# Second MLP: the old chunk drained one block earlier, four weight splits moved behind blocks 2 to 5

## What was changed

The drain of the old chunk on VectorE (drain_lo when the second MLP begins, drain_out in it) moves from block 2, between the second and third of its operations, to block 1, ahead of its last one. The splits of pieces 12 to 15 on VectorE (new_second) and GpSimd (low_second) move from ahead of blocks 0 to 3 to behind blocks 2 to 5. ScalarE's program, with its own half of the first drain (drain_hi, in block 2), TensorE's and the DMA queue's stay as they are.

```diff
@@ gpsimd
             for f in range(FT):
-                if f < MLAG:
-                    low_second(FT - MLAG + f)
                 rational_step(0, f, first=True)
+                if 2 <= f < MLAG + 2:
+                    low_second(FT - MLAG + f - 2)
@@ vector, rational(c, f, drain)
                 dve.scalar_tensor_tensor(out=p, in0=p, scalar=a_neg[:, 1:2], in1=h, op0=ALU.add,
                                          op1=ALU.mult).then_inc(r_cubic, 1)
-                if f == 2:
-                    drain(c - 1)
                 dve.wait_ge(r_seed, s + 1)
                 dve.scalar_tensor_tensor(out=q, in0=q, scalar=DENOM, in1=r, op0=ALU.add,
                                          op1=ALU.mult).then_inc(r_check, 1)
                 dve.wait_ge(r_cubic, s + 1)
                 dve.scalar_tensor_tensor(out=p, in0=p, scalar=a_neg[:, 0:1], in1=r, op0=ALU.add,
                                          op1=ALU.mult).then_inc(r_prod, 1)
+                if f == 1:
+                    drain(c - 1)
                 dve.wait_ge(r_check, s + 1)
                 dve.wait_ge(r_prod, s + 1)
                 dve.scalar_tensor_tensor(out=q, in0=q, scalar=2.0, in1=p, op0=ALU.subtract,
@@ vector, main loop
             for f in range(FT):
-                if f < MLAG:
-                    new_second(FT - MLAG + f)
                 rational(0, f, drain=lambda c: drain_lo(CHUNKS - 1))
+                if 2 <= f < MLAG + 2:
+                    new_second(FT - MLAG + f - 2)
```

## What the kernel has to compute

```python
def _moe_ref(x, w_in, w_out):
    h = x @ w_in
    g = np.maximum(h, 0.0) + np.log1p(np.exp(-np.abs(h)))
    return (g @ w_out).astype(np.float32)

def _moe2_ref(x, w_in, w_out, a, b):
    h = x @ w_in
    h2 = h * h
    h3 = h2 * h
    P = a[0] + a[1] * h + a[2] * h2 + a[3] * h3
    Q = 1.0 + np.abs(b[0]) * np.abs(h) + np.abs(b[1]) * h2
    g = P / (Q + 1e-06)
    return (g @ w_out).astype(np.float32)
```

## The kernel as it stood

| | before |
|---|---|
| device time, median of three | 835.96 us |
| the profiled execution's own time | 836.55 us |
| its span | 834.8 us |
| granted TensorE clock, mean | 0.995 |
| TensorE busy | 779.1 us (93%) |
| VectorE busy | 556.0 us (67%) |
| ScalarE busy | 492.1 us (59%) |
| GpSimd busy | 332.6 us (40%) |

### One profiled run, no edit

The page is one execution under the profiler, slowest core; times in us unless marked ns, Lnnn a source line. Parts: engine busy times, 40 slices in busy tenths (PEclk is TensorE's granted clock), DMA queues, the critical chain, the costliest instruction groups (busy, mean ns, idle before and its releaser), DMA issues.

```text
span 834.8 us, 13594 instructions
## 1 busy us (share of the span) xinstructions
PE 779.1 (93%) x4369; PEld 673.8 (81%) x4369; DVE 556.0 (67%) x1047; ACT 492.1 (59%) x973; POOL 332.6 (40%) x348
## 2 busy tenths in 40 slices
PE   3798888987989999999999999998999999999997
PEld 1565555665656699999999999997998999999996
DVE  2678878787788575343343345547888888887885
ACT  2676766766767543343343343347776777777774
POOL 1545535445445295000000015665444445454443
PEclk9999999999999999999999999999999999999999
DMA  6375383562743142000000004420001001000101
GB/s 181 70 189 125 81 196 68 145 166 55 187 96 72 61 113 65 1 2 1 0 0 0 0 26 138 126 89 1 1 1 38 1 1 38 0 0 0 38 0 38
DMA packets 24465, 50.26 MB, mean 60 GB/s; under 512 B 3952, under 2 KB 6000, under 8 KB 24432
## 3 DMA queue, kind: packets, MB, share of 16 engines
q1 hardware_dynamic: 24432, 49.86, 23.2%
HBM read 26.25 MB, written 3.15 MB: 35 GB/s over the span
## 4 chain that ended last, share of the span: by engine, by line
PE 72%; DVE 14%; issue 6%; ACT 5%; POOL 1%; DVEq 1%; DMA 0%; ACTq 0%; SPq 0%; POOLq 0%
PE bank_s L1050 27%; PE bank_t L1007 14%; PE bank_o L1007 14%; PE bank_o L936 6%; PE bank_t L922 6%; PE bank_s L909 5%; DVE neg_max L689 3%; DVE el_q L837 2%; DVE q_lo L662 2%; DVE el_q L830 1%; DVE el_p L833 1%; ACT el_r L610 1%; ACT el_r L608 1%; PE bank_t L879 1%; ACT probsT L494 1%
## 5 line engine op out<-in xcount | busy, mean ns | idle before, releaser
L342 POOL TENSOR_SCALAR probs<-probs,row_inv 128x768 f32<-128x768 f32 x96 | 87.8, 915 | 149.5 <-DVE row_inv L702 149.1
L922 PEld LDWEIGHTS bank_t<-ident,probs 128*128 128x128 f32 x576 | 65.1, 143 | 53.8 <-issue 29.7
L483 ACT ACTIVATE probs<-bank_s,neg_max 128x768 f32<-128x768 f32 x96 | 86.3, 899 | 31.6 <-DVE neg_max L689 30.7
L922 PE MATMUL bank_t<-ident,probs 128*128 128x128 f32 x576 | 84.3, 283 | 18.9 <-ACT probsT L494 12.6
L689 DVE TENSOR_REDUCE neg_max<-bank_s 128x1 f32<-128x768 f32 x96 | 91.2, 950 | 14.9 <-PE bank_s L909 12.2
L909 PE MATMUL bank_s<-k_op,q_op 80*128 80x384 f32 (+1 forms) x384 | 95.3, 372 | 4.7 <-DMA k_op<-clT 3.9
L388 POOL TENSOR_TENSOR win_lo<-stage,win_hi 128x512 fp32r<-128x512 f32 x16 | 21.3, 1331 | 191.7 <-DVE win_hi L787 191.7
L408 POOL TENSOR_TENSOR el_q<-el_a,el_v 128x384 f32<-128x384 f32 x64 | 66.9, 1045 | 75.4 <-ACT el_v L589 75.4
L709 DVE COPY probsT<-bank_t 128x384 f32<-128x384 f32 x96 | 53.0, 552 | 53.4 <-PE bank_t L922 53.3
L414 POOL TENSOR_TENSOR g_lo<-el_q,g_hi 128x384 fp32r<-128x384 f32 x64 | 65.3, 1021 | 54.9 <-ACT g_hi L599 54.9
L1007 PE MATMUL bank_o<-x_hi,win_lo 128*128 (+1 forms) x256 | 86.1, 336 | 0.0
(11 more groups left out here) (113 smaller groups left out, 1741.9 us busy)
## 6 DMA issues: line engine op xcount, KB each, us to landing
stage<-in_w SPq DMA_DIRECT2D x32, 256.0 KB, 4.0
stage<-in_m SPq DMA_DIRECT2D x32, 256.0 KB, 2.7
q_op<-q_hi SPq DMA_DIRECT2D x16, 384.0 KB, 4.0
k_op<-k_hi SPq DMA_DIRECT2D x32, 192.0 KB, 4.4
raw_q<-in_qT SPq DMA_DIRECT2D x8, 384.0 KB, 3.3
raw_k<-in_kT SPq DMA_DIRECT2D x8, 384.0 KB, 3.9
v_sb<-in_v SPq DMA_DIRECT2D x16, 192.0 KB, 2.6
q_op<-q_lo SPq DMA_DIRECT2D x16, 192.0 KB, 4.3
```

Source lines behind the costliest of these rows:

```text
L342: pool.tensor_scalar(probs[:, t % 4], probs[:, t % 4], row_inv[:, t % 4:t % 4 + 1], 1.0, ALU.mult, ALU.mult).then_inc(normed, 1)
L483: act.activation(probs[:, t % 4].rearrange("p (i n) -> p i n", i=2), bank_s[:, 2 * (t % 2):2 * (t % 2) + 2, 0:HALF], ACT.Exp, bias=neg_max ...
L922: last = pe.transpose(bank_t[:, i, j * P:(j + 1) * P], probs[:, t % 4, k:k + P], ident[:])
```

## Measured

Change in run time: +0.44%.

| | before | after |
|---|---|---|
| device time, median of 22 and 22 runs | 835.67 us (834.3 to 839.91) | 840.19 us (836.71 to 842.66) |
| ratio after to before | | 1.0044, 95% interval 1.003 to 1.0058 |
| the profiled execution's own time, its span | 836.55, 834.8 us | 837.53, 835.7 us |
| from step 3 of the second MLP to the end of the span | 272.63 us | 275.53 us |
| of this, up to TensorE's last first product | 257.86 us | 257.44 us |

A forecast was written before the change was run, and what follows sets the result against it. The prediction took TensorE to bound the second MLP, a block's first product every 4.20 us. Its terms, -4.3 + 3.5 - 0.6 + 0.3 = -1.1 us, took 835.96 to about 834.9 us, range 831.8 to 838.8.

The forecast's parts named there:

- 5.5 us could be won: Second MLP: 2.6 us gap for x_lo, 1.7 us of low clock after it, 1.2 us at the first output drain.
- the first gap: TensorE's 2.6 us wait for x_lo when the second MLP takes over bank_s; expected to vanish, with its clock loss -4.3 us.
- The three gaps: TensorE waits from the slow piece blocks, now blocks 2 to 5: 0.7 to 1.4 us each, at full clock.
- the 3.5 us of the sum: Cost of the three gaps: three more blocks at 5.6 instead of 4.2 us, less 0.7 us slack.
- two later drains ... may cost 0.3 us between them: Two later output drains, now in front of the block's last VectorE operation: +0.3 us together.
- the wait at the first output drain: TensorE's 1.2 us gap at the first drain of an output chunk, expected to shrink to about 0.6 us: -0.6 us.
- The other side that was named: Three gaps in a row pull the clock down, 1.7 us twice or more: about 839 us; slower by over 0.5% given 0.09.

The follow-up runs named there:

- the fastest kernel: Changed kernel with el_u ahead of el_v on ScalarE and pieces spread (VectorE behind blocks 2, 5, 8, 11): 829.51 us against 836.53 before, ratio 0.9905.

## Looking back

### Why the prediction was wrong

Forecast was 834.9 us, no change; measured was a slowdown of 0.44%, 835.67 to 840.19 us, outside the range.

**The main cause.** The output drains in block 1, ahead of the block's last VectorE operation, leave TensorE waiting in its last three steps, 0.8 and 1.8 us. Call "the stretch" what runs from step 3 of the second MLP to the end. Up to TensorE's last first product it takes 257.9 us in before and 257.4 us in after. From there to the end it takes 14.8 us in before and 18.1 us in after, 3.3 us more. That is the whole loss of 2.9 us in the stretch, and it is the same in three traces of the changed kernel.

**What was right: what the kernel before loses.** The prediction said that 5.5 us could be won between the waits for the first drain, the low clock behind it and the first output drain. With the two scaling operands of the activation swapped on ScalarE and the weight pieces spread over the chunk, the trace shows no wait of TensorE in the second MLP, and the stretch takes 267.1 us against 272.6 before: 5.5 us. (Up to the last first product it is 5.9 us; the last steps are 0.3 us longer with the swap.)

**What was right: the first gap goes, and three come with the pieces.** The wait of 2.6 us for the drain of the first MLP (x_lo) vanished and the clock behind it stayed full. It was the pieces that did this: moved alone they remove the wait, while both drains moved alone leave 1.6 us of it. The three gaps were forecast at 0.7, 1.4 and 1.4 us and measured at 0.6, 1.2 and 1.2 us. A wait costs more than the profile lists as idle, because the idle time is counted from the modelled end of the matmul before it: at the 1.22 us gap of the kernel before, the starts lie 1.56 and then 0.33 us apart where 0.17 and 0.23 us are usual, (1.56 - 0.17) + (0.33 - 0.23) = 1.49 us, 0.27 us more. Taken for each, these three cost 3.0 + 0.8 = 3.8 us (an estimate), near the 3.5 us of the sum.

**The step that failed: "two later drains ... may cost 0.3 us between them".** The sum put 0.3 us on the output drains standing ahead of the block's last VectorE operation, without a row for it. They cost 3.3 us, and not at the drains but in the last steps, where TensorE has only second products left and works one off in 2.1 us. The prediction asked what a drain adds to its own block. It did not ask whether the activation chain (round VectorE and ScalarE, 4.16 us a block against TensorE's 4.20) still gains on TensorE. In before it does: from block 2 of the second chunk to block 2 of the third it takes 66.7 us, against 67.2 us of TensorE, and it is ahead when the last steps come. With the drains in block 1 it takes 67.3 us and gains nothing.

**A second term was mis-sized: the wait at the first output drain, 1.2 us, "shrinks to about 0.6 us, since the shifted chain arrives with less slack".** It was 1.4 us in the first trace of after and 1.1 us in two more. Two effects work against each other here. The earlier drain alone takes the wait to 0.25 us. The pieces alone take it to 3.85 us: they leave the chain later. Against the start of step 3 it ended block 6 of the first chunk after 27.4 us in before (589.58 - 562.17) and after 29.5 us in after (589.63 - 560.17), and at 4.16 us a block it had not won these 2.1 us back by the first output drain.

**The test of that cause.** With the output drains alone moved, the last steps take 18.1 us, as in the changed kernel. With the pieces alone moved they take 14.8 us, as in before. That leaves the place of the drains. Why the chain has so little room was not seen in the page of before, though it stands there: its last VectorE operation takes 1.17 us on average, which hides two cases, 1.40 us where GpSimd's denominator starts first and 0.56 us where it does not. With only the order of two ScalarE operations swapped, so that GpSimd starts later, that operation takes 0.56 us in all 64 blocks, a late chain takes 3.78 us a block, and the last steps of the changed kernel take 15.1 us. Its stretch goes from 275.5 to 270.7 us and its time to 834.8 us, beside 836.86 us of the kernel before on the same chip. The three late gaps are gone; those of the pieces remain. Why the drain in block 1 in particular keeps the chain in the 1.40 us case stays open.

**Both halves of the change cost time alone.** With the pieces moved alone the stretch is 274.8 us (one wait of 3.85 us at the first output drain, and a lower clock behind it), with both drains moved alone 276.4 us, with the output drains alone 273.7 us, against 272.6 us before. They do not add up. The last figure has the luck of a full clock behind the 2.6 us wait, which in before cost 1.7 us. The drains do harm only while the chain has no room: in the fastest kernel they may stand in block 1 or 2, 267.1 us either way.

**The other side that was named did not happen as named.** The prediction saw 839 us, close to what was measured, by the three gaps in the first chunk pulling the clock down. All three traces of the changed kernel have full clock there, and the loss is there without it. But in two variants with the same late gaps (GpSimd's low parts one block later, and the pieces spread without the swap) the clock fell to 0.50 behind the 1.8 us gap in the last steps, which cost 1.4 us. The longer executions of the changed kernel, whose mean clock is mostly 0.993 to 0.996, may have the same; none of them was traced, so this is not shown. A second source of scatter is a dip of the clock between 34 and 50 us, in the attention part, in kernels with and without the change: step 3 of the second MLP began at 559.8 us in a trace of the changed kernel without that dip and at 562.3 us in one with it. The medians differed by 4.5, 2.1 and 2.9 us in three comparisons with the kernel before; what is above 2.9 us is not explained by experiments here.

### What to carry to other kernels

Compare the period of the busiest engine with the period of the serial chain that feeds it, over several blocks; where they are equal within a per cent, a delay in the chain is kept until the busy engine next needs something from it, and work put into the chain can take away the little by which it gains. Look at the end of the kernel too, where the busy engine has less to do per block: what a chain without room costs shows there, far from the change. Look at the durations of one instruction one by one, not at their mean: two values, one of them 0.84 us longer, showed two engines excluding each other, and moving one start by about 0.4 us took 4.8 us off the second MLP of the changed kernel. Compare traces from a common point in the program rather than by their whole spans, when the part ahead of it varies.

### What the runs showed of the hardware that was not expected

- VectorE's operation with two SBUF inputs (128x384) and GpSimd's (128x384) hold each other up: with GpSimd 0.03 us ahead VectorE takes 1.40 us, with VectorE 0.04 us ahead it takes 0.56 us. The loser lost 0.84 us on VectorE (1.40 - 0.56) and 0.39 us on GpSimd (1.40 - 1.01).
- The copy of a weight piece on VectorE (fp32 to fp32r, 128x512, one SBUF input) took 0.42 us alone and 1.25 us where GpSimd's denominator was at work.
- The clock does not follow from the length of a gap alone. A gap of 2.64 us on TensorE was followed by a clock of 0.56 over 3 us in the kernel before and by full clock in the kernel with the output drains moved alone. The last gap of 1.8 us was followed by full clock in all three traces of the changed kernel, and by 0.50 over 2 us with the low parts a block later and with the pieces spread without the swap. One of 3.85 us, with the pieces alone, was followed by 0.80 over 5 us.
